# A fused attention, gating and channel-mixing kernel: x is added on VectorE instead of by identity matmuls, the gate's sum stays in PSUM, w_out's first two tiles and the last stores are reordered

**Trace summary.** How to read it: one execution, slowest core, us unless ns; L and a number is a source line. 1 busy time by engine, 2 the same in 40 slices (tenths; PEclk the granted TensorE clock), 3 DMA queues, 4 the chain that set the end, 5 groups by cost and what they waited for, 6 DMA issues and landing times.

```text
span 1413.2 us, 20709 instructions
## 1 busy us (share of the span) xinstructions
PE 1376.6 (97%) x7613; PEld 1207.6 (85%) x7613; DVE 931.3 (66%) x1498; ACT 678.7 (48%) x1125; POOL 694.7 (49%) x504
## 2 busy tenths in 40 slices
PE   6999999999999999999999999999999999999998
PEld 5888989999999989897888888888888888888886
DVE  7777869687878787753345656755575555755554
ACT  6765565655665555533344344443354333543332
POOL 6583646363655637332573445635465355733320
PEclk9999999999999999999999999999999999999999
DMA  8523231313132322023424211241221511212111
GB/s 188 131 57 90 48 100 28 92 40 85 44 84 61 70 75 56 34 90 109 131 78 136 73 37 54 60 155 54 60 58 33 179 61 30 60 56 94 60 45 60
DMA packets 202559, 107.88 MB, mean 76 GB/s; under 512 B 138560, under 2 KB 179648, under 8 KB 201472
## 3 DMA queue, kind: packets, MB, share of 16 engines
q1 hardware_dynamic: 198464, 106.06, 26.6%
q10 hardware_dynamic: 4032, 0.98, 0.4%
HBM read 88.12 MB, written 18.87 MB: 76 GB/s over the span
## 4 chain that ended last, share of the span: by engine, by line
PE 87%; SPq 4%; DVE 4%; POOL 3%; DMA 1%; issue 1%; ACT 0%; DVEq 0%
PE psum L757 18%; PE psum L1018 9%; PE psum L1020 9%; PE psum L1019 9%; PE psum L952 7%; PE psum L954 7%; PE psum L955 7%; PE psum L747 2%; PE psum L746 2%; PE psum L745 2%; SPq L488 2%; SPq L494 1%; PE psum L944 1%; PE psum L942 1%; PE psum L943 1%; PE psum L695 1%
## 5 line engine op out<-in xcount | busy, mean ns | idle before, releaser
L1649 POOL TENSOR_TENSOR w_lo<-w_full,w_hi 128x768 fp32r<-128x768 f32 (+1 forms) x72 | 177.4, 2467 | 160.8 <-ACT w_hi L1201 160.0
L2140 DVE TENSOR_TENSOR r_buf<-psum,r_buf 128x512 f32<-128x512 f32 x260 | 178.8, 689 | 79.8 <-PE psum L1020 72.9
L1018 PE MATMUL psum<-hid_hi,w_hi 128*128 128x512 f32 x576 | 225.3, 391 | 0.2 <-DVE hid_lo L2112 0.2
L1020 PE MATMUL psum<-hid_hi,w_lo 128*128 128x512 f32 x576 | 224.3, 389 | 0.0
L1019 PE MATMUL psum<-hid_lo,w_hi 128*128 128x512 f32 x576 | 224.2, 389 | 0.0
L1201 ACT ACTIVATE hid_full<-psum 128x512 f32<-128x512 f32 x128 | 76.6, 598 | 232.1 <-PE psum L955 232.1
L952 PE MATMUL psum<-ub_hi,w_hi 128*128 128x512 f32 x448 | 176.1, 393 | 0.0
L955 PE MATMUL psum<-ub_hi,w_lo 128*128 128x512 f32 x448 | 174.5, 389 | 0.0
L954 PE MATMUL psum<-ub_lo,w_hi 128*128 128x512 f32 x448 | 174.4, 389 | 0.0
L1434 ACT ACTIVATE hid_hi<-hid_full 128x512 fp32r<-128x512 f32 x128 | 79.5, 630 | 145.4 <-DVE hid_full L2130 118.2
L2112 DVE SCALAR_TENSOR_TENSOR hid_lo<-hid_full,hid_hi 128x512 fp32r<-128x512 f32 x128 | 92.0, 719 | 58.3 <-ACT hid_hi L1434 58.2
(11 more groups left out here) (177 smaller groups left out, 3359.6 us busy)
## 6 DMA issues: line engine op xcount, KB each, us to landing
w_full<-in_moe_w_ch SPq DMA_DIRECT2D x40, 512.0 KB, 3.7
w_full<-in_moe_w_ch SPq DMA_DIRECT2D x40, 256.0 KB, 2.7
v_full<-in_v SPq DMA_DIRECT2D x64, 128.0 KB, 2.7
u_scratch<-us SPq DMA_DIRECT2D x32, 256.0 KB, 2.0
r_buf<-u_scratch SPq DMA_DIRECT2D x16, 512.0 KB, 9.1
out_dram<-obuf SPq DMA_DIRECT2D x8, 1024.0 KB, 6.9
k_full<-in_k SPq DMA_DIRECT2D x62, 128.0 KB, 2.7
q_full<-in_q SPq DMA_DIRECT2D x60, 128.0 KB, 2.7
```

The lines of the kernel that those rows point to most:

```text
L1018: mm(o, w2_hi[:, s, r, wc], hid_hi[:, s, r, ch], start=(fresh and r == 0), stop=False)
L1020: last = mm(o, w2_lo[:, s, r, wc], hid_hi[:, s, r, ch], start=False, stop=(full and r == 1))
L1649: return nc.gpsimd.tensor_tensor(o, a, hi.bitcast(F32), ALU.subtract)
L2140: ve.tensor_tensor(r[:, n, ch, :], psum[:, n, :], r[:, n, ch, :], ALU.add).then_inc(e_ready.sem, 1)
```

**Old kernel.**

| | before |
|---|---|
| median of three runs | 1414.7 us |
| the profiled execution, its own time | 1415.01 us |
| its span | 1413.2 us |
| TensorE matmul (PE) busy | 1376.6 us, 97% of the span |
| VectorE (DVE) busy | 931.3 us, 66% |
| ScalarE (ACT) busy | 678.7 us, 48% |
| GpSimd (POOL) busy | 694.7 us, 49% |
| PE's share of the chain that ended last | 87% |
| mean granted clock of TensorE | 0.998 of full speed |
| from 392 to 425 us (gate's end to the first `v_half` of the next batch): PE, DVE, ACT, POOL busy | 32.42, 26.26, 19.83, 14.47 of 33.00 us |

**Reference program.**

```python
# attention, 8 batches x 8 heads x 576 tokens x 64
q_s = softmax(q, axis=-1);  k_s = softmax(k, axis=2)
kv = einsum('bhsd,bhse->bhde', k_s, v)
x = einsum('bhsd,bhde->bhse', q_s, kv)          # as (8, 576, 512)
# gated MLP
h = gelu(x @ w_in);  u, v = h[..., :512], h[..., 512:]
v_n = (v - mean(v)) / sqrt(var(v) + 1e-6) * g_ln
v_s = einsum('ts,bsd->btd', w_sg, v_n) + b_sg[None, :, None]
x = x + (u * v_s) @ w_out
# token mixing of rank 32, then a channel MLP
u = x + ((x.transpose(0, 2, 1) @ U) @ V).transpose(0, 2, 1)
return u + relu(u @ w_ch1) @ w_ch2               # (8, 576, 512)
```

**Patch.** The two identity products per bank in `y_t` are gone. GpSimd adds `xT_hi` and `xT_lo` into `xT_sum`, which lies in the memory of `xT_lo`, and VectorE adds it to the PSUM tile as it copies the tile out; before, ScalarE copied the tile. In `gate`, the scaled sum goes back to its PSUM slot instead of to `tmp_u`, and the product with u is a second VectorE operation from there. Waits for a gate slot are therefore on the product (`gf_ready`), not on the sum. The first two w_out tiles are interleaved (`y_t_first_two`): three quarters of tile 0, then tile 1 with attention work of the next batch between its quarters, with tile 0's last quarter ahead of tile 1's. Several calls on all engines move; among them, in the last batch, `plain1(0, 0)` and `plain1(0, 1)` of the channel MLP go to before the transposes `y` and before `t1`, with other PSUM banks. The last chunk's first 384 output columns are copied and stored from one queue, the last 128 columns are transposed into banks 0 and 1, copied, and stored from ScalarE's queue. The diff is cut: ScalarE's order in `batch`, constants, semaphores and the choice of banks for `plain1` are left out.

```diff
@@ -224,7 +231,8 @@
         wout_hi, _ = place("wout_hi", [P, KT, D], F32R)
         xT_hi, _ = place("xT_hi", [P, KT, SXD], F32R)
-        xT_lo, _ = place("xT_lo", [P, KT, SXD], F32R)
+        xT_lo, o = place("xT_lo", [P, KT, SXD], F32R)
+        xT_sum, _ = place("xT_sum", [P, KT, SXD], F32, o)
         g_hi, g_at = place("g_hi", [P, KT, S], F32R)
...
@@ -517,11 +527,14 @@
                     sp.wait_ge(kv_done.sem, kv_done.done(pb, pp))
                     load_k(nc.sync, b, p)
-                    load_v(nc.sync, b, p)
+                    if p != 3:
+                        load_v(nc.sync, b, p)
                 for p in pairs:
                     pb, pp = (b, p - 2) if p >= 2 else (b - 1, p + 2)
                     sp.wait_ge(qT_done.sem, qT_done.done(pb, pp))
                     load_q(nc.sync, b, p)
+                if 3 in pairs:
+                    load_v(nc.sync, b, 3)
...
@@ -600,13 +613,11 @@
             def store_last():
-                last_tokens = out[:, SM:S, :].rearrange("(j r) p n -> r p j n", r=2)
-                for j in (0, 2):
-                    sp.wait_ge(ob_ready.sem, turn_n(NPAIR - 1, 4 + j // 2))
-                    sp.wait_ge(obd_ready.sem, j // 2 + 1)
-                    for r in range(2):
-                        nc.sync.dma_start(last_tokens[r, :, j:j + 2], obuf[r * SR:(r + 1) * SR, 1, j:j + 2, :]
-                                          ).then_inc(st_out[1], 16)
+                sp.wait_ge(ob_ready.sem, turn_n(NPAIR - 1, 5))
+                sp.wait_ge(obd_ready.sem, 2)
+                for r in range(2):
+                    nc.sync.dma_start(last_tokens[r, :, :, 0:LASTN], obuf[r * SR:(r + 1) * SR, 1, :, 0:LASTN]
+                                      ).then_inc(st_out[1], 16)
...
@@ -779,7 +790,7 @@
                     pe.wait_ge(ug_ready.sem, ug_ready.done(b, m + 1))
                 else:
-                    pe.wait_ge(gs_ready.sem, gs_ready.done(b, 0))
+                    pe.wait_ge(gf_ready.sem, gf_ready.done(b, 0))
                 cols = slice(m * P, (m + 1) * P)
...
@@ -798,37 +809,37 @@
                 last.then_inc(gate_done.sem, 1)
-            def y_t(b, m, n=None):
-
-                if m == 0:
-                    pe.wait_ge(gs_ready.sem, gs_ready.done(b, 1))
-                elif m == 1:
-                    pe.wait_ge(gs_ready.sem, gs_ready.done(b, 3))
-                else:
-                    pe.wait_ge(yt_ready.sem, yt_ready.done(b, m - 2))
-                slot = YT_SLOT[m]
-                for part in (xT_hi, xT_lo):
-                    for h in range(2):
-                        mm(feat_bank(slot, h)[:, 0:HALF], identr[:, :], part[:, m, h * HALF:(h + 1) * HALF],
-                           start=(part is xT_hi), stop=False)
+            def y_t_part(b, m, kk):
+
                 cols = slice(m * P, (m + 1) * P)
+                return three(YT_SLOT[m], wout_hi[:, kk, cols], wout_lo[:, kk, cols], g_hi[:, kk], g_lo[:, kk],
+                             kk == 0, kk == KT - 1)
+
+            def y_t_first_two(b, n=None):
+
+                pe.wait_ge(gf_ready.sem, gf_ready.done(b, 1))
+                for kk in range(3):
+                    pe.wait_ge(gl_ready.sem, gl_ready.done(b, kk))
+                    y_t_part(b, 0, kk)
+                pe.wait_ge(gf_ready.sem, gf_ready.done(b, 3))
+                y_t_part(b, 1, 0)
+                if n is not None:
+                    qT(n, 1, (qTl_ready.sem, qTl_ready.done(n, 0)))
+                y_t_part(b, 1, 1)
+                y_t_part(b, 1, 2)
+                if n is not None:
+                    kmax_T(n, 1)
+                pe.wait_ge(gl3_ready.sem, gl3_ready.done(b))
+                y_t_part(b, 0, 3).then_inc(yt_done.sem, 1)
+                if n is not None:
+                    kmax_B(n, 1)
+                y_t_part(b, 1, 3).then_inc(yt_done.sem, 1)
+
+            def y_t(b, m):
+
+                pe.wait_ge(yt_ready.sem, yt_ready.done(b, m - 2))
                 for kk in range(KT):
-                    if m == 1 and kk == 1 and n is not None:
-                        kmax_T(n, 1)
-                    if m == 1 and kk == 3 and n is not None:
-                        kmax_B(n, 1)
-                    if m == 0 and kk < 3:
-                        pe.wait_ge(gl_ready.sem, gl_ready.done(b, kk))
-                    elif m == 0:
-                        pe.wait_ge(gh_ready.sem, gh_ready.done(b, kk))
-                        three(slot, wout_hi[:, kk, cols], wout_lo[:, kk, cols], g_hi[:, kk], None, False, False)
-                        pe.wait_ge(gl3_ready.sem, gl3_ready.done(b))
-                        for h in range(2):
-                            last = mm(feat_bank(slot, h)[:, 0:HALF], wout_hi[:, kk, cols],
-                                      g_lo[:, kk, h * HALF:(h + 1) * HALF], start=False, stop=True)
-                        continue
-                    last = three(slot, wout_hi[:, kk, cols], wout_lo[:, kk, cols], g_hi[:, kk], g_lo[:, kk],
-                                 False, kk == KT - 1)
+                    last = y_t_part(b, m, kk)
                 last.then_inc(yt_done.sem, 1)
...
@@ -1061,23 +1074,21 @@
                 gating(b, 3)
                 if first:
-                    pe.wait_ge(s_identr, 1)
                     pe.wait_ge(s_lo["wout"], KT)
                 if not last:
-                    qT(n, 0, (gs_ready.sem, gs_ready.done(b, 2)))
-                y_t(b, 0)
-                y_t(b, 1, n)
-                if not last:
-                    qT(n, 1, (qTl_ready.sem, qTl_ready.done(n, 0)))
+                    qT(n, 0, (gf_ready.sem, gf_ready.done(b, 2)))
+                y_t_first_two(b, n)
                 y_t(b, 2)
+                if not last:
+                    kv(n, 2)
                 y_t(b, 3)
                 if not last:
-                    kv(n, 2)
                     pe.wait_ge(ksub_ready.sem, ksub_ready.done(n, 3))
+                    qT(n, 2)
+                else:
+                    plain1(0, 0)
                 y(b, 0)
                 y(b, 1)
-                if not last:
-                    qT(n, 2)
                 y(b, 2)
...
@@ -1093,17 +1104,15 @@
                     pe.wait_ge(s_lo["u"], 1)
                     pe.wait_ge(s_lo["v"], 1)
+                if last:
+                    plain1(0, 1)
                 t1(b)
                 if not last:
                     v_half(n, 0)
-                else:
-                    plain1(0, 0)
                 mix(b, 0, None if last else (xl_ready.sem, xl_ready.done(n, 1)))
                 mix(b, 1)
                 if not last:
                     v_half(n, 1, (t1l_ready.sem, t1l_ready.done(b)))
-                else:
-                    plain1(0, 1)
                 mix(b, 2, (wc_ready.sem, wc_ready.done(b, 0)))
...
@@ -1183,16 +1192,20 @@
             second(LASTU, 6)
             turn_out(NPAIR - 1, 3)
-            second(LASTU, 7)
-            for n in range(KT):
+
+            def turn_last(n):
                 pe.wait_ge(e_ready.sem, add_n(LASTU, 4 + n))
                 for j in range(4):
                     if n == 0:
                         pe.wait_ge(ob_ready.sem, turn_n(NPAIR - 1, j))
-                    r = nc.tensor.transpose(psum[:, LAST_BANK[j], n * P:(n + 1) * P],
-                                            r_buf[NPAIR % 2][:, n, 1, j * P:(j + 1) * P], ident[:, :])
-                    if n == KT - 1:
+                    o = psum[:, LAST_BANK[j], n * P:(n + 1) * P] if n < 3 else psum[:, j // 2, (j % 2) * P:(j % 2 + 1) * P]
+                    r = nc.tensor.transpose(o, r_buf[NPAIR % 2][:, n, 1, j * P:(j + 1) * P], ident[:, :])
+                    if n == 2 or n == 3 and j % 2:
                         r.then_inc(oT_done.sem, 1)
+
+            second(LASTU, 7)
+            for n in range(KT):
+                turn_last(n)
...
@@ -1638,9 +1632,18 @@
             for j in range(4):
                 out_c(NPAIR - 1, j)
-            out_c(NPAIR - 1, 4)
-            act.wait_ge(oT_done.sem, turn_n(NPAIR - 1, 6))
-            copy(obuf[:, 1, 2], psum[:, LAST_BANK[2], :]).then_inc(ob_ready.sem, 1)
+            act.wait_ge(st_out[1], 16 * (NPAIR - 1))
+            for j in (0, 2):
+                act.wait_ge(oT_done.sem, turn_n(NPAIR - 1, 4 + j))
+                copy(obuf[:, 1, j, 0:LASTN], psum[:, LAST_BANK[j], 0:LASTN]).then_inc(ob_ready.sem, 1)
+            act.wait_ge(oT_done.sem, turn_n(NPAIR - 1, 8))
+            copy(obuf[:, 1, 0:2, LASTN:D], psum[:, 0, 0:2 * P].rearrange("p (j n) -> p j n", j=2)
+                 ).then_inc(ob_ready.sem, 1)
+            act.wait_ge(ob_ready.sem, turn_n(NPAIR - 1, 6))
+            act.wait_ge(obd_ready.sem, 3)
+            for r in range(2):
+                nc.scalar.dma_start(last_tokens[r, :, :, LASTN:D], obuf[r * SR:(r + 1) * SR, 1, :, LASTN:D]
+                                    ).then_inc(st_out[1], 16)
...
@@ -1680,6 +1683,11 @@
                 pool.wait_ge(vnh_ready.sem, vnh_ready.done(b, j))
```

(143 more changed lines are left out.)

**Effect.** New time over old: 0.9941, so faster.

The changed kernel takes 1406.8 us (median of four runs, 1406.04 to 1406.95) against 1414.59 us before (four runs, 1414.39 to 1415.22): a ratio of 0.9941, 95% interval 0.9929 to 0.9954. That is 7.8 us faster, about half of the 16.5 us that were forecast.

What follows compares the result with a forecast made beforehand. The prediction took TensorE to bound the part that changes. Its terms, 17.0 + 2 + 1.5 - 4 = 16.5 us saved, gave 1398.2 us; it predicted 1398 us, with a range of 1393 to 1406 us.

Steps and rivals of the forecast that it cites:

- The identity products take 17.0 us, the main term: W_out stage: TensorE no longer runs 0.53 us of products per tile, 4 tiles in 8 batches, saving 17.0 us.
- small new waits of 0.5 us in each of the 8 batches: Ahead of the transposes and kmax products: VectorE's four PSUM additions per batch make TensorE wait, costing 4 us in all.
- The channel MLP's first two blocks fill the waits of 0.7 and 1.5 us in the last batch: Last batch, ahead of the transposes and t1: moved blocks give TensorE work during its waits, saving about 2 us.
- At the end half of the issues go, 1.5 us: After the last transposes: only 128 columns left to copy and two issues instead of four, saving 1.5 us.
- The strongest way to the other side: Each batch: late additions and qT_lo hold TensorE over 2.6 us, ending about 1418 us; slower by over 0.2% had chance 0.04.
- the 20.5 us: Whole kernel: the forecast gains of 17.0, 2 and 1.5 us, before 4 us of new waits are taken off.

**Why the prediction was right in direction and half wrong in size.**

The main cause of the gain is the one that was named: TensorE no longer runs 128 identity products. With products of the same size put back, and all else as after the change, the kernel took 1419.48 us, 12.7 us more than the 1406.8 us of the change (13.3 us when each is taken as a ratio to the kernel before beside it) and more than the whole gain of 7.8 us. What else the change did took back some 5 us.

**The identity products take 17.0 us, the main term.** The mechanism was right. In the third to seventh batch the kernel gained 1.51 us each of the 2.1 us that the products took.

**Against it stand small new waits of 0.5 us in each of the 8 batches, since VectorE's slack shrinks.** Right in the middle batches: 2.1 - 1.5 is 0.6 us. The addition of x takes 0.76 us, as estimated (0.75). The step that failed was to price the first batch like the rest. There the kernel lost 2.9 us where a gain of 1.6 us was forecast: 4.5 us, about half of the error. Two other traces with the same first batch lost 1.4 and 2.7 us, so the size is sure to some 1.5 us only.

The prediction counted VectorE's busy time and not the order of its list in that batch, where the weights U and V are split besides. VectorE's low part of the gate's last quarter was held by GpSimd's unbroken run (7.32 us instead of 0.98 before); ScalarE's part of U, which stands in VectorE's list ahead of the column maxima of k, now came behind a copy that waits for TensorE; the low part of V was held by the last x sum (3.13 instead of 1.2 us). TensorE waited 2.2 us for the column maxima and 2.4 us for the first w_out tile with x added, and then ran for some 4 us at a granted clock of 0.57, in which one w_out tile took 4.80 us; the next took 3.24. Letting GpSimd wait for VectorE's subtraction, by itself, gained nothing (1406.9 us), because U was as late; moving the first x sum by itself only shifted the wait. With GpSimd's wait and the splits of U and V moved, both of TensorE's waits went, and the stretch from the first batch's first u product (the gated MLP's first) to its first token-mixing product took 62.40 us; after the change it took 65.85, and 64.33 and 65.68 us in the two other traces with that first batch.

**The channel MLP's first two blocks fill the waits of 0.7 and 1.5 us in the last batch, so about 2 us go.** Wrong in sign. The first block does fill its wait; the second itself waits 0.9 us, until the low part of y is split off and its bank is free, so the wait of 1.5 us is only shortened. And the prediction did not ask what the blocks had covered in their old places: now TensorE has nothing to do while the result of the first token-mixing product is split (1.4 us) and the second one's tiles are copied out (0.5 us), the next block waits 0.8 us for the low part of an earlier block's hidden values, and a stretch at the lower clock follows. With the two blocks put back the kernel took 1402.15 us instead of 1406.8 (4.6 us less, 3.2 us when taken by the ratios), and the last batch was 3.6 us shorter.

**A gain that the prediction left out hid this.** In the w_out stage of the last batch TensorE had waited 1.2 and 1.3 us for the gate's high and low parts and had then run for 3.75 us at a granted clock of 0.54; after the change all of this is gone. With the blocks put back, that batch takes 41.83 us from its first u product to the transposes behind w_out, before the change 48.06 us: 6.2 us less, of which 2.1 are products, 2.5 are these waits and the rest is about what the lower clock costs. The waits stay away with the products put back, so it is not the products; that the interleaving of the first two w_out tiles removed them was not tried by itself. So it is luck that the last batch as a whole came out near its forecast (2.6 us shorter, against 3.6).

**At the end half of the issues go, 1.5 us.** Wrong in sign: the stretch from the last transposes to the end grew from 8.73 to 9.58 us, and was 8.77 us with the old stores. The last issue does end earlier (4.92 instead of 5.54 us after the transposes begin: 1400.24 - 1395.32 and 1410.01 - 1404.47). But from there to the end it is 4.7 instead of 3.2 us. The prediction counted issues and copies and left out what follows them: the last 9 us move about as many bytes as before (1.97 and 2.10 MB) in 1216 instead of 720 packets. That the packets are the cause was not tried by itself. The Trainium skill's page "DMA: Bandwidth & Descriptors", section "Issuing engines are not separate DMA queues", says that issuing from several engines saves only the time of the issues. The trace agrees: the 0.6 us of issues are all that was saved.

**The strongest way to the other side, that VectorE becomes the bound of the stretch in each batch,** did not come. In the middle batches no wait of TensorE is over 0.35 us, and products put back there cost 1.6 us per batch. Its price did not add up either: 2.6 us in each of 8 batches eat the 20.5 us and end near 1415 us, not at 1418.

The losses that runs removed one at a time are 1.9 to 3.4 us (the order of the first batch), 3.6 us (the two blocks) and 0.8 us (the stores) in their traces. Without them 1406.8 would be some 1399 to 1400.5 us, an estimate: this sum wasn't run as one kernel.

**What to carry to other kernels.**

Work taken off the bounding engine pays in every round of a loop, but the first and last rounds have other lists: read their waits in their own rows before the gain is multiplied by the number of rounds. When a block of work is moved to fill a wait, ask what it covered where it stood; moved out of there it opened more waits than it closed. And when one wait is cured and nothing is gained, look for a second cause that ends at nearly the same moment: here GpSimd's run and ScalarE's order each made VectorE late by itself. Where a stretch at the lower clock can fall differently from one execution to the next, as here, compare more than two traces before a difference of a microsecond is put down to an edit.

**What the runs showed of the hardware.**

**VectorE can be held through a whole run of GpSimd instructions.** A 128x576 subtraction with both operands in SBUF took 7.32 us while GpSimd worked without a gap, 2.94 us when GpSimd had to wait for it after two instructions, and 0.87 to 1.77 us in other batches. The gate's product, which reads one operand from PSUM after the change, took 0.756 to 0.760 us in all of its 32 instances; with both operands in SBUF it had taken 0.758 to 2.427 us. The Trainium skill's page "SBUF — State Buffer", section "Who interferes with whom", says that a VectorE instruction with two SBUF inputs contends with a GpSimd instruction that reads SBUF, and that one with at most one such input, outside VectorE's two-port modes, does not. The trace agrees, by the gate's product above. Of the two-port modes the same section says that whoever issues first holds the shared ports for the whole instruction. Here VectorE was held over five GpSimd instructions of about 1.4 us each, longer than one instruction. Why the kernel before, whose GpSimd was as busy there, had 0.98 us stays open.

**The clock fell behind a few short waits, and not in the same place each time.** After waits of 1.67, 2.16 and 2.44 us, with work between them, TensorE's granted clock was 0.57 from 106 to 110 us. In two other runs with the same first batch the lower clock came earlier, right behind the wait of 1.7 us: 0.54 from 93.0 to 96.75 us with the old stores, 0.52 from 93.75 to 97.25 us with the channel MLP's blocks back. No w_out tile was slowed behind the later waits there, but the stretch to the first token-mixing product took 64.33 us in the one and 65.68 us in the other, against 65.85. So what such a stretch costs depends on what it delays, and these traces do not settle it.
